# Attention, token mixer and channel mixer on one core: three steps of the attention loop change places

### What is the reference?

```python
def _attn_ref(q, k, v):
    ...
    q_rot, k_rot = (rotate(q), rotate(k))
    scale = 1.0 / np.sqrt(D)
    scores = scale * np.matmul(q_rot, k_rot.transpose(0, 1, 3, 2))
    scores = scores - np.max(scores, axis=-1, keepdims=True)
    attn = np.exp(scores)
    attn = attn / (np.sum(attn, axis=-1, keepdims=True) + 1e-09)
    return np.matmul(attn, v).astype(np.float32)

def reference(**kwargs):
    ...
    attn_out = _attn_ref(**attn_kwargs)
    B, H, S, D = attn_out.shape
    x = np.ascontiguousarray(attn_out.transpose(0, 2, 1, 3)).reshape(B, S, H * D)
    x = _moe_ref(x=x, **moe_kwargs)
    return _moe2_ref(x=x, **moe2_kwargs)
```

### What does the change do?

ScalarE copies the fourth group (H3) ahead of the second exponential (E1), and rounds the values (v0) between the fourth exponential and the copy of the second output span instead of ahead of the first. GpSimd subtracts the rounded values of a head in the next slot, inside `rotate`, behind the two products.

```diff
-    ACT_ORDER = steps("H0 H1 E0 P0 H2 P1 P2 E1 H3 v0 O0 H4 H5 P3 E2 H6 H7 E3 O1 E4")
+    ACT_ORDER = steps("H0 H1 E0 P0 H2 P1 P2 H3 E1 O0 H4 H5 P3 E2 H6 H7 E3 v0 O1 E4")
...
                 if not first:
-
+                    split_v(it, 1 - i, kk - 3)
                     add_tiny(it, 1 - i, kk - 3)
...
             def split_v(it, i, kk):
+                if isinstance(it, int) and it * 2 + kk < 0:
+                    return
...
                     scale_x(it - 2)
-                split_v(it, 0, 0)
                 pool.wait_ge(w_hi, it + 1)
                 rotate(it, 1, 3, False)
                 split_w1_lo(it)
-                split_v(it, 1, 1)
...
+            split_v(last, 1, -1)
             add_tiny(last, 1, -1)
             scale_x(last - 2)
+            piece_of_wv(last)
             split_v(last, 0, 0)
-            piece_of_wv(last)
             add_tiny(last, 0, 0)
             scale_x(last - 1)
+            piece_of_wv(last + 1)
             split_v(last, 1, 1)
-            piece_of_wv(last + 1)
             add_tiny(last, 1, 1)
```

### Where does the old version spend its time?

The page is one execution under the profiler, slowest core; times in us unless marked ns, Lnnn a source line. Parts: engine busy times, 40 slices in busy tenths (PEclk is TensorE's granted clock), DMA queues, the critical chain, the costliest instruction groups (busy, mean ns, idle before and its releaser), DMA issues.

```text
span 968.6 us, 17790 instructions
## 1 busy us (share of the span) xinstructions
PE 930.4 (96%) x6192; PEld 879.7 (91%) x6192; DVE 777.0 (80%) x1266; ACT 549.6 (57%) x1264; POOL 525.9 (54%) x566
## 2 busy tenths in 40 slices
PE   4999999999999989999999999999989999999996
PEld 3888888888888879999999999999879999999996
DVE  5888888888888868799899989544787787777785
ACT  3999999999999965444444344225332233222333
POOL 6787787778788431677777763019771222102230
PEclk9999999999999989999999999999999999999998
DMA  4233323332222100344444443705549784688303
GB/s 110 65 82 80 85 74 80 100 92 59 65 52 56 42 14 23 98 147 147 146 146 146 147 136 105 289 19 242 228 196 356 250 299 165 235 298 309 109 24 131
DMA packets 143706, 131.87 MB, mean 136 GB/s; under 512 B 67184, under 2 KB 123536, under 8 KB 143632
## 3 DMA queue, kind: packets, MB, share of 16 engines
q1 hardware_dynamic: 143344, 130.60, 41.3%
q10 hardware_dynamic: 288, 0.33, 0.1%
HBM read 87.56 MB, written 43.34 MB: 135 GB/s over the span
## 4 chain that ended last, share of the span: by engine, by line
PE 76%; ACT 16%; DVE 4%; issue 4%; DMA 0%; SPq 0%; DVEq 0%; ACTq 0%
PE psum L970 19%; PE psum L972 19%; PE psum L971 19%; ACT probs L1255 5%; PE psum L958 5%; PE psum L938 4%; PE psum L920 4%; ACT pT_whole L1268 3%; ACT pT_hi L1268 3%; PE psum L952 3%; ACT qT L1238 2%; PE psum L909 2%; ACT o_lo L1275 1%; PE psum L1057 1%; DVE h_op L1767 1%
## 5 line engine op out<-in xcount | busy, mean ns | idle before, releaser
L938 PE MATMUL psum<-ident,probs 128*128 128x128 f32 x800 | 121.4, 277 | 5.4 <-ACT pT_whole L1268 5.4
L1532 DVE TENSOR_REDUCE neg_max<-psum 128x1 f32<-128x576 f32 (+1 forms) x160 | 119.8, 749 | 5.4 <-PE psum L920 3.9
L1255 ACT ACTIVATE probs<-psum,neg_max 128x576 f32<-128x576 f32 (+1 forms) x160 | 118.2, 738 | 6.1 <-DVE neg_max L1532 4.6
L938 PEld LDWEIGHTS psum<-ident,probs 128*128 128x128 f32 x800 | 96.0, 142 | 19.0 <-ACT pT_whole L1268 12.5
L920 PE MATMUL psum<-kT_hi,qT 128*128 128x288 f32 x320 | 101.4, 331 | 2.4 <-DVE kT_lo L1516 1.4
L869 POOL TENSOR_TENSOR xT<-xT,down_copy 128x768 f32<-128x768 f32 x18 | 34.3, 1913 | 124.2 <-DVE xT L1807 124.0
L970 PE MATMUL psum<-h_op,w_slot 128*128 128x384 f32 x252 | 86.8, 345 | 7.1 <-DVE xT L1783 5.8
L920 PE MATMUL psum<-kT_lo,qT 128*128 128x288 f32 x320 | 91.2, 299 | 0.0
L1268 ACT ACTIVATE pT_hi<-psum 128x320 fp32r<-128x320 f32 (+1 forms) x192 | 84.0, 454 | 8.1 <-PE psum L938 5.6
L970 PE MATMUL psum<-u_op,w_slot 128*128 128x384 f32 x252 | 85.3, 338 | 3.0 <-DVE c L1730 1.3
L972 PE MATMUL psum<-h_op,w_slot 128*128 128x384 f32 x252 | 85.1, 338 | 0.0
(11 more groups left out here) (169 smaller groups left out, 2936.4 us busy)
## 6 DMA issues: line engine op xcount, KB each, us to landing
u_op<-u_kept SPq DMA_DIRECT2D x42, 768.0 KB, 5.8
u_kept<-u_op SPq DMA_DIRECT2D x21, 768.0 KB, 3.2
w_slot<-up_w_kept SPq DMA_DIRECT2D x21, 512.0 KB, 7.1
w_slot<-down_w_kept SPq DMA_DIRECT2D x21, 512.0 KB, 4.5
raw_piece<-in_moe_w_ch_dram SPq DMA_DIRECT2D x96, 64.0 KB, 2.4
up_w_kept<-piece_hi SPq DMA_DIRECT2D x12, 448.0 KB, 2.8
up_w_kept<-piece_lo SPq DMA_DIRECT2D x12, 448.0 KB, 3.7
down_w_kept<-piece_hi SPq DMA_DIRECT2D x12, 448.0 KB, 2.8
```

Of the source, the lines that this page charges most:

```text
L938: ins = t.transpose(bank[:, at:at + P], probs[i][:, tile, at_key:at_key + P], ident[:, :])
L1255: a.activation(probs[i][0:m, tile, :].rearrange("p (x n) -> p x n", x=2), score_banks[(NT * kk + tile) % 2][0:m, :, 0:HALF], ACT.Exp, bias ...
L1532: d_.tensor_reduce(neg_max[0:m, at:at + 1], score_banks[at][0:m, :, 0:HALF], AX.XY, ALU.max, negate=True).then_inc(maxed, 1)
```

### How long did it take before?

| what | value |
|---|---|
| median of three runs | 969.87 us |
| profiled execution, its own time | 970.5 us |
| its span in the trace | 968.6 us |
| busy in the span: PE, ACT, DVE, POOL | 930.4, 549.6, 777.0, 525.9 us |
| exponential on ScalarE (L1255), mean | 738 ns |
| copy of a transposed group (L1268), mean | 454 ns |

### What happened to the run time?

New time over old: 0.9905, so faster.

| | before | after |
|---|---|---|
| median | 969.73 us (4 runs) | 961.85 us (4 runs) |
| ratio, 95% interval | | 0.9905 [0.9891, 0.992] |
| profiled execution, its own time / its span | 970.5 / 968.6 us | 962.21 / 960.4 us |
| one head, first-span copy to the next or second-span copy to the next | 10.45 us | 10.13 us |
| last second-span copy starts | 366.14 us | 357.67 us |

The kernel is faster by 0.95%, with an interval from 0.8 to 1.1%; the two medians of the table alone give 0.8%. The last copy of an output span on ScalarE starts 8.5 us earlier, and the span is 8.2 us shorter: all of the difference arises in the attention, which ends near 366 us in the kernel before, not near 340. (One of the runs of before took 1125.49 us; the ratio leaves it out.)

A forecast was written before the change was run, and what follows sets the result against it. ScalarE and TensorE were taken to bound the attention head of 10.45 us together. Winning 0.33 of at most 0.43 us a head over 31 heads gives 10 us: 969.9 - 10 = 960 us, range 955 to 968.

The forecast's parts named there:

- reason given for the guess: Per head, 0.33 of 0.43 us: fourth transposes end as ScalarE turns to them; exponential, 0.42 us later, nearly touches fourth score.
- the handover at the fourth copy: Attention head: sixth group's weight loads wait 0.41 us for ScalarE's fourth-group copy, behind an exponential; copying first removes this.
- What the rounding held up: Moving the 0.47 us rounding lets first output span and copies of groups five and six come about 0.45 us earlier.
- The cap: ScalarE's idle gap before the second span's copy, filled by the rounding: about 0.43 us a head at most.
- 0.87 us fits: GpSimd's subtraction fits behind the products, where GpSimd idled 2.01 us; its value is needed only at next head's first weighing.
- The way to the other side: Rounding delays second span's copy and last exponential by 0.47 us, earlier copy gains nothing: 15 us over 31 heads, 984 us.

### Why was the prediction right, and where it was right for the wrong reason?

- **The time.** 960 us was forecast in a range from 955 to 968, and 961.85 us measured. The sum was 31 heads at 0.33 us, 10 us in all. Per head 0.32 us came, the idle time of TensorE's weight loads falling from 1.32 to 1.01 us. Between the medians this made 7.9 us, and 9.5 us where both kernels were timed again on another chip (971.74 and 962.26 us); in the traces of the first pair, a slower start took 1.3 us back (last section). The 0.33 us itself was partly luck: it was the most that can be won, 0.43 us, less a guess, and neither reason given for the guess shows in the rows. The fourth copy starts 0.03 us behind its transposes (201.49 to 201.52) and ScalarE isn't idle ahead of it, and the fourth score's first weights load at 203.04, 0.36 us behind the end of the later exponential.
- **The main cause.** The gain is the rounding's move out from ahead of ScalarE's copies of groups five and six, not the fourth copy's move. With the rounding moved alone (and GpSimd's subtraction with it) the kernel took 962.17 us beside 971.74 for the kernel before and 962.26 for the whole change; with the copy ahead of the exponential alone it took 972.50 us. The prediction named the handover at the fourth copy as "the wait that the change acts on". This is the step that failed. That wait of 0.41 us, of the sixth group's transposes for the fourth copy, stays with the rounding moved alone, 0.42 us a head, and costs nothing: TensorE's next steps, the fourth weighing and the seventh group's transposes, need later copies of ScalarE's same list, so TensorE waits there if it doesn't wait before. Where the 0.41 us was taken away alone, the wait of the fourth weighing grew from 0.16 to 0.56 us. In the whole change the 0.42 us is gone, and waits of 0.21, 0.18 and 0.17 us stand behind it that the kernel with the rounding moved alone doesn't show; both take 10.13 us a head.
- **Why the copy's place is worth nothing.** Copy and exponential both stand ahead of the first-span copy. With the rounding gone, that copy starts 1.16 us after the first of the two in the one order (200.94 to 202.10) and 1.19 us after it in the other (201.52 to 202.71). With the rounding in between it was 1.53 us.
- **What the rounding held up.** The prediction said that the first-span copy and the copies of groups five and six would come about 0.45 us earlier, and took this for what keeps the gain from being lost. The step was right, if a little large (the first-span copy starts 1.16 to 1.19 us behind the first of exponential and copy, and not 1.53 us), and it was the main effect, not only what lets another gain through. With the rounding behind the first-span copy but ahead of the two group copies nothing was won (973.21 us beside 972.41, the seventh group's transposes waiting 0.50 us); directly behind the two copies three quarters were (964.77 us). The kernel that took 973.21 us has GpSimd's subtraction at its new place too, so the gain isn't that move's.
- **The cap.** The prediction read ScalarE's gap of 0.43 us ahead of the second-span copy as the most that a head can win. The rows bear this out. In the kernel after, that gap is 0.08 us, so it shrank by 0.35 us, and 0.32 us is what came. It is ScalarE's only longer gap in a head, and a head without it lasts 10.0 to 10.1 us in every kernel but the one of 1011.67 us: 10.45 - 0.43 before, 10.25 - 0.24 with the rounding directly behind the two group copies, 10.13 - 0.08 after. As long as ScalarE's list holds this work, a head can't be shorter than that. The chain that ended last doesn't say which engine sets the pace: TensorE has 92% of it in the kernel after, but 76%, with ScalarE's 18%, in the equally fast kernel with the rounding moved alone.
- **GpSimd.** The forecast that 0.87 us fits where GpSimd idled 2.01 us was right. The move is needed: with both ScalarE moves and the subtraction ahead of the products as before, the kernel took 1011.67 us, a head of 11.8 us, since GpSimd waited 3.84 us for the rounding and VectorE 2.47 us for the sums behind it.
- **The way to the other side**, a rounding that delays the last exponential by its full 0.47 us, didn't occur: the rounding ends 0.05 us before the last weighing, for which the second-span copy has to wait in any case (207.25 and 207.30), so it delays nothing, while heads got shorter by 0.32 us.

### What carries over to other kernels?

Where an engine's in-order list feeds several consumers, ask of each wait what stands directly behind it. A wait of 0.41 us, the longest of the head, was worth nothing here, since the next wait was for a later step of the same list; the step of 0.47 us in front of those later steps, which no wait named, was worth the whole 1%. Exchanging two neighbours that are both ahead of the real limit moved nothing; taking a step out from ahead of it did. And when a producer moves to the end of a round, look at every in-order consumer of it: left at its old place, the consumer stops all that is listed behind it, which here made the kernel 4% slower.

### What was not expected of the hardware?

TensorE reaches its full pace at another point from trace to trace. Up to nearly 17 us every kernel issues the same TensorE work, and its matmuls of 288 columns start 0.24 us apart. That is one column a cycle at 1.2 GHz, the lower of the clock's two levels; later, at full pace, they start 0.13 us apart. In the traces with the copy alone and with the rounding between the first-span copy and the group copies the full pace is there from 17.2 to 17.5 us on; in the kernel before it is there at 19.2 us and is lost again from 21.5 to about 25 us; in the kernel after half pace lasts until about 26.6 us. Two timelines follow, of TensorE in the kernel before and then in the kernel after: the transposes of keys and the first transposes of probabilities:

```profile
19.23 0.66 PE L909 MATMUL psum<-ident,rot_k 128*128 128x128 f32 x4 [0.94 <-DVE kT_lo L1511]
...
23.35 1.79 PE L938 MATMUL psum<-ident,probs 128*128 128x128 f32 x8
```

```profile
19.26 1.12 PE L910 MATMUL psum<-ident,rot_k 128*128 128x128 f32 x4 [0.85 <-DVE kT_lo L1512]
...
24.25 1.91 PE L939 MATMUL psum<-ident,probs 128*128 128x128 f32 x8
```

The first copy of an output span comes at 28.1 us in the earliest trace, 29.4 in the kernel before and 30.7 in the kernel after, so this start cost the profiled execution of the kernel after 1.3 us beside the one of before. The rounding's place doesn't explain it: the kernel with the rounding directly behind the group copies has it in the first head where the kernel before has it, and starts late too (30.0 us). What sets the point is open. The granted clock doesn't tell it here either: from 22 to 24 us the windows show 0.50 for the kernel before and 1.00 for the kernel after, though both run at half pace there.

The Trainium skill (TensorE: Matmul & The Clock Gate, "Part 1: The HAM clock gate") says that the same kernel may show different numbers of slow matmuls at its start from run to run, and warns that the trace's clock events have been unreliable. The traces here agree with the second, with the 1.00 beside half pace. On the first they show less: the wide spread, from 17.2 to 26.6 us, is between kernels, and the one kernel that was traced twice, the kernel after, reached full pace at 26.6 and at about 26.0 us.
